# Gate scaling of gathered rows, order of the first routing, and order of the small table loads

**Profile.** The page is one execution under the profiler, slowest core; times in us unless marked ns, Lnnn a source line. Parts: engine busy times, 40 slices in busy tenths (PEclk is TensorE's granted clock), DMA queues, the critical chain, the costliest instruction groups (busy, mean ns, idle before and its releaser), DMA issues.

```text
span 492.1 us, 7949 instructions
## 1 busy us (share of the span) xinstructions
PE 479.3 (97%) x2975; PEld 413.9 (84%) x2976; DVE 248.8 (51%) x430; ACT 205.3 (42%) x340; POOL 51.3 (10%) x66
## 2 busy tenths in 40 slices
PE   7989999999999999999999999999999999999995
PEld 4777879998999999998888888888888888888883
DVE  7467857667446335346444455444444445444441
ACT  7445454424335244335343444433343544333431
POOL 2543620050000000000000000200000030000003
PEclk9999999999999999999999999999999999999999
DMA  7899699256222524333322222542222252310002
GB/s 238 252 353 301 179 321 348 90 174 211 87 85 87 172 85 147 109 121 106 116 87 85 87 85 88 178 150 100 85 87 86 85 172 92 125 40 3 0 0 87
DMA packets 46406, 65.24 MB, mean 133 GB/s; under 512 B 2721, under 2 KB 30498, under 8 KB 46370
## 3 DMA queue, kind: packets, MB, share of 16 engines
q1 hardware_dynamic: 37906, 54.92, 33.7%
q0 software_dynamic: 1920, 6.29, 3.7%
q10 hardware_dynamic: 6544, 3.54, 2.4%
HBM read 58.06 MB, written 6.29 MB: 131 GB/s over the span
## 4 chain that ended last, share of the span: by engine, by line
PE 87%; DMA 4%; DVE 4%; issue 1%; POOL 1%; ACT 1%; DVEq 0%; ACTq 0%; POOLq 0%
PE ps L1111 14%; PE ps L1143 13%; PE ps L1145 13%; PE ps L1113 13%; PE ps L1112 13%; PE ps L1144 13%; DMA kv_in<-in_kv 2%; PE ps L1081 2%; DMA rows<-x_scratch,ids 2%; PE ps L979 1%; PE ps L1010 1%; PE ps L990 1%; PE ps L1006 1%; DVE rows L659 1%; DMA lam_c<-in_lam 1%
## 5 line engine op out<-in xcount | busy, mean ns | idle before, releaser
L847 DVE TENSOR_TENSOR w_lo<-w_raw,w_hi 128x1024 fp32r<-128x1024 f32 x80 | 94.6, 1222 | 65.9 <-ACT w_hi L519 65.8
L1111 PE MATMUL ps<-x_hi,w_hi 128*128 128x512 f32 (+2 forms) x320 | 120.3, 376 | 1.9 <-DVE h_lo L877 1.1
L1113 PE MATMUL ps<-x_hi,w_lo 128*128 128x512 f32 (+2 forms) x320 | 119.2, 372 | 0.0
L1112 PE MATMUL ps<-x_lo,w_hi 128*128 128x512 f32 (+2 forms) x320 | 118.8, 371 | 0.0
L519 ACT ACTIVATE w_hi<-w_raw 128x1024 fp32r<-128x1024 f32 x80 | 80.5, 1052 | 53.3 <-PE ps L1145 51.0
L934 DVE SCALAR_TENSOR_TENSOR stage<-stage,ps 128x512 f32<-128x512 f32 x48 | 33.0, 687 | 101.2 <-ACT stage L610 100.2
L610 ACT ACTIVATE stage<-ps,half 128x512 f32<-128x512 f32 x48 | 33.1, 689 | 117.6 <-PE ps L1113 117.6
L1143 PE MATMUL ps<-w_hi,h_hi 128*128 128x512 f32 x192 | 75.9, 395 | 0.0
L1145 PE MATMUL ps<-w_hi,h_lo 128*128 128x512 f32 x192 | 75.4, 393 | 0.0
L1144 PE MATMUL ps<-w_lo,h_hi 128*128 128x512 f32 x192 | 74.7, 389 | 0.0
L1111 PEld LDWEIGHTS ps<-x_hi,w_hi 128*128 128x128 f32 x320 | 60.0, 188 | 10.5 <-issue 1.3
(11 more groups left out here) (140 smaller groups left out, 456.0 us busy)
## 6 DMA issues: line engine op xcount, KB each, us to landing
w_raw<-in_moe_w SPq DMA_DIRECT2D x32, 512.0 KB, 4.9
w_raw<-in_moe_w_in SPq DMA_DIRECT2D x24, 512.0 KB, 3.4
w_raw<-in_moe_w_out SPq DMA_DIRECT2D x24, 512.0 KB, 5.0
qk_in<-in_qk SPq DMA_DIRECT2D x16, 384.0 KB, 5.3
kv_in<-in_kv SPq DMA_DIRECT2D x15, 384.0 KB, 5.3
x_scratch<-stage ACTq DMA_DIRECT2D x16, 192.0 KB, 5.0
kv_in<-in_kv ACTq DMA_DIRECT2D x1, 384.0 KB, 3.7
mask<-powers SPq DMA_DIRECT2D x6, 64.0 KB, 4.7
```

The costliest lines, as they stand in the source:

```text
L847: dve.tensor_tensor(w_lo[p % 2][:, part, :], w_raw[p % 4][:, part, :], w_hi[p % 2][:, part, :].bitcast(F32), ALU.subtract).then_inc(s_wlo, 1)
L1111: pe.matmul(bank_out, sh_, mh_, start=(z == 0), stop=False)
L1112: pe.matmul(bank_out, sh_, ml_, start=False, stop=False)
L1113: ins = pe.matmul(bank_out, sl_, mh_, start=False, stop=(z == len(pairs) - 1))
```

**Old kernel.**

| what | value |
|---|---|
| time, median of 3 runs | 492.94 us (492.69 to 493.82) |
| the profiled execution, own time | 493.94 us |
| its span in the trace | 492.1 us |
| PE (TensorE matmuls) busy | 479.3 us, 97% |
| PEld (weight loads) busy | 413.9 us, 84% |
| DVE (VectorE) busy | 248.8 us, 51% |
| ACT (ScalarE) busy | 205.3 us, 42% |
| POOL (GpSimd) busy | 51.3 us, 10% |
| share of TensorE in the chain that ended last | 87% |
| share of DMA in that chain | 4% |

**Task.**

```python
# attention: q, k, v are 2 x 8 x 768 x 64, lam one decay per head
intra = (qb @ kb.T * Dmask) @ vb
out[block] = intra + (qb * lam_pow) @ kv_state
kv_state = lam_block * kv_state + (kb * rev_pow).T @ vb
# experts: x is 1536 x 512, w1 8 x 512 x 1024, w2 8 x 1024 x 512
logits = x @ w_gate + modality_bias[modality_id]
e_idx = argmax(logits, axis=1)
gate_w = softmax(logits)[arange(N), e_idx]
for e in range(8):
    h = maximum(x[e_idx == e] @ w1[e], 0)
    out[e_idx == e] = gate_w[e_idx == e, None] * (h @ w2[e])
# feed-forward: w_in 512 x 2048, w_out 2048 x 512
h = x @ w_in
return (h * clip(h + 3, 0, 6) / 6) @ w_out
```

**Patch.** The gate weight is no longer multiplied in by the transposing product. Before, the sorted gates were spread into a diagonal matrix for each tile (gate_diagonals) and the product of the gathered rows with it gave the scaled transpose. Now the sorted gates are copied out of PSUM (sorted_gates), VectorE multiplies each gathered tile in place by them (gated_rows), and TensorE transposes with the identity. The first batch's routing stands one step earlier in the queues, and the four tiles behind attention are taken in another order: tiles 0 and 1 in step 15, tiles 2 and 3 ahead of the last two steps' logits. In the load queue, the tables tbl, half and row stand behind the loads of step 6 (tbl) and of step 7 (half and row).

```diff
--- before.py
+++ after.py
@@ -104,7 +104,7 @@
         id_parts = sb("id_parts", [P, NTB, 2, NTB], BF16)
         gate_parts = sb("gate_parts", [P, NTB, 3, NTB], BF16)
         gate_rest = sb("gate_rest", [P, 2, NTB, NTB])
-        diag = sb("diag", [P, NTB, P])
+        gate_sorted = sb("gate_sorted", [P, NTB])
         ids = sb("ids", [P, NT], I32)
         out_ids = sb("out_ids", [P, NT], I32)
         gate = sb("gate", [P, NTB])
@@ -218,7 +218,8 @@
         s_til = sem("s_til")
         s_gate = sem("s_gate")
         s_gp = sem("s_gp")
-        s_diag = sem("s_diag")
+        s_sg = sem("s_sg")
+        s_gr = sem("s_gr")
         s_first = sem("s_first")
         s_col = sem("s_col")
         s_idp = sem("s_idp")
@@ -309,15 +310,19 @@
             sp.wait_ge(s_pw, 29)
             load_mask(4)
             load_mask(5)
-            sp.dma_start(tbl[:, :], tbl_in).then_inc(s_tbl, 16)
             load_kv(4)
             load_qk(5)
             load_kv(5)
+            load_qk(6)
             load_mask(6)
             load_mask(7)
+            load_kv(6)
+            sp.dma_start(tbl[:, :], tbl_in).then_inc(s_tbl, 16)
+            load_qk(7)
+            load_kv(7)
             sp.dma_start(half[:, :], half_in).then_inc(s_row, 16)
             sp.dma_start(row[:, :], row_in).then_inc(s_row, 16)
-            for n in range(6, NH):
+            for n in range(8, NH):
                 load_qk(n)
                 load_kv(n)
 
@@ -433,13 +438,15 @@
                 if n == 12:
                     token_parts(0)
                 if n == 13:
-                    sorted_gate_parts(0)
-                if n == 14:
                     stored_rows(0)
                     gather(0)
+                    sorted_gate_parts(0)
                     gather(1)
-            for t in range(2, NTB):
-                gather(t)
+                    gather(2)
+                if n == 14:
+                    gather(3)
+            gather(4)
+            gather(5)
             token_parts(1)
             stored_rows(1)
             gather(NTB)
@@ -546,16 +553,18 @@
                     decayed_keys(t + 1)
                 if 0 <= t - 1 < NH:
                     feature_rows(t - 1)
+                if t == NH:
+                    sorted_hi(2)
+                    sorted_hi(3)
                 if 0 <= t - 2 < NH:
                     token_rows(t - 2)
                     store_rows(t - 2)
                 if t == 11:
                     exponentials(0)
                 if t == NH - 1:
+                    sorted_hi(0)
+                    sorted_hi(1)
                     w_hi_part(0, 0, 0, 0)
-                if t >= NH:
-                    sorted_hi(2 * (t - NH))
-                    sorted_hi(2 * (t - NH) + 1)
             w_hi_part(0, 0, 0, 1)
             w_hi_part(0, 1, 0, 0)
 
@@ -761,12 +770,15 @@
                 link(dve.tensor_scalar(mx[:, :], mx[:, :], 1e-9, None, ALU.add))
                 dve.reciprocal(gate[:, :], mx[:, :]).then_inc(s_gate, 1)
 
-            def gate_diagonals(b):
-                wide = [P, NTB, P]
+            def sorted_gates(b):
                 dve.wait_ge(s_sid, 2 * b + 2)
-                dve.tensor_tensor(diag[:, :, :], ident.unsqueeze(1).to_broadcast(wide),
-                                  ps[:, BR, R_GATE:R_GATE + NTB].unsqueeze(2).to_broadcast(wide), ALU.mult)\
-                   .then_inc(s_diag, 1)
+                dve.tensor_copy(gate_sorted[:, :], ps[:, BR, R_GATE:R_GATE + NTB]).then_inc(s_sg, 1)
+                dve.wait_ge(s_sg, b + 1)
+
+            def gated_rows(t):
+                dve.wait_ge(s_srt[t % 4], 16 * (t // 4 + 1))
+                dve.tensor_scalar(rows[:, t % NTB, :], rows[:, t % NTB, :], gate_sorted[:, t % NTB:t % NTB + 1], None,
+                                  ALU.mult).then_inc(s_gr, 1)
 
             tri8 = row[0:1, R_TRI8:R_TRI8 + E * E].rearrange("p (a b) -> p a b", a=E)
             sidx = row[0:1, R_SIDX:R_SIDX + NALL * E].rearrange("p (s e) -> p s e", e=E)
@@ -823,8 +835,11 @@
 
             for t in range(NH):
                 masked_scores(t)
+                if t == NH - 1:
+                    gated_rows(0)
+                    gated_rows(1)
                 states(t)
-                if t == 6:
+                if t == 8:
                     token_biases()
                 if t == 9:
                     logit_rows(0)
@@ -832,14 +847,14 @@
                     expert_choice(0)
                 if t == 11:
                     positions(0)
+                    lanes(0)
                 if t == 12:
-                    lanes(0)
+                    token_ids(0)
                     gates(0)
-                if t == 13:
-                    token_ids(0)
                     expert_slots(0)
                     first_experts()
-            gate_diagonals(0)
+                if t == 14:
+                    sorted_gates(0)
 
             def w_lo_part(gp, p, part):
 
@@ -861,17 +876,23 @@
                 dve.tensor_tensor(x_lo[:, :, cols], ps[:, TB + t % 2, :].rearrange("p (c i) -> p c i", c=KC),
                                   x_hi[:, :, cols].bitcast(F32), ALU.subtract).then_inc(s_xl, 1)
 
-            w_lo_part(0, 0, 0)
             sorted_lo(0)
             sorted_lo(1)
-            logit_rows(1)
+            gated_rows(2)
+            gated_rows(3)
+            w_lo_part(0, 0, 0)
             sorted_lo(2)
             sorted_lo(3)
+            logit_rows(1)
+            gated_rows(4)
+            gated_rows(5)
             w_lo_part(0, 0, 1)
             w_lo_part(0, 1, 0)
 
             def slot(s, index=None):
                 for j in range(J1):
+                    if index == 1 and j < NTB:
+                        gated_rows(NTB + j)
 
                     dve.wait_ge(s_hhi, 8 * s + j + 1)
                     dve.scalar_tensor_tensor(h_lo[:, j % 4, 0:SLOT], ps[:, HB + j % 2, 0:SLOT], 0.0,
@@ -896,7 +917,7 @@
                         expert_columns(1)
                     if index == 0 and j == 7:
                         all_slots()
-                        gate_diagonals(1)
+                        sorted_gates(1)
                     if index == 1 and 1 <= j <= NTB:
                         sorted_lo(NTB + j - 1)
 
@@ -1073,13 +1094,11 @@
                 ins.then_inc(s_xt, 1)
 
             def sorted_transposes(t):
-                pe.wait_ge(s_diag, t // NTB + 1)
-                pe.wait_ge(s_srt[t % 4], 16 * (t // 4 + 1))
+                pe.wait_ge(s_gr, t + 1)
                 if t >= 2:
                     pe.wait_ge(s_xl, t - 1)
                 for c in range(KC):
-                    ins = pe.matmul(ps[:, TB + t % 2, c * P:(c + 1) * P], rows[:, t % NTB, c * P:(c + 1) * P],
-                                    diag[:, t % NTB, :], start=True, stop=True)
+                    ins = pe.transpose(ps[:, TB + t % 2, c * P:(c + 1) * P], rows[:, t % NTB, c * P:(c + 1) * P], ident)
                 ins.then_inc(s_st_t, 1)
 
             for t in range(NH + 2):
@@ -1092,18 +1111,21 @@
                     state_products(t)
                 if 0 <= t - 1 < NH:
                     outputs(t - 1)
+                if t == 11:
+                    prefix_sums(0)
+                if t == NH:
+                    sorted_transposes(2)
+                    sorted_transposes(3)
                 if 0 <= t - 2 < NH:
                     logits(t - 2)
                     token_transposes(t - 2)
-                if t == 11:
-                    prefix_sums(0)
+                if t == 12:
+                    sort_ids(0)
                 if t == 13:
-                    sort_ids(0)
-                if t == 14:
                     sort_gates(0)
-                if t >= NH:
-                    sorted_transposes(2 * (t - NH))
-                    sorted_transposes(2 * (t - NH) + 1)
+                if t == NH - 1:
+                    sorted_transposes(0)
+                    sorted_transposes(1)
 
             def product(bank_out, pairs):
```

**Effect.** The edit saved 0.98% of the run time.

The changed kernel took 489.15 us (median of 4 runs, 488.94 to 489.64) against 493.38 us for the kernel before in the same comparison (492.69 to 496.07): a ratio of 0.9902 (95% interval 0.9879 to 0.9926). The profiled execution took 488.99 us with a span of 487.2 us, 4.9 us less than the 492.1 us of before.

What follows compares the result with a forecast made beforehand. From about 29 us TensorE hardly idles, so time taken from its queue or waits comes off the end. Front -1.5, junction -1.8, transposes -2.0 and h_lo -0.4 sum to -5.7 us: 492.94 to 487.2 us, range 484.8 to 490.2.

Steps and rivals of the forecast that it cites:

- Transposes: Inside slots 0 and 1: transposes with the identity replace products with the diagonal, 0.25 us for each of eight tiles, about -2.0 us.
- Junction of attention and slot 0: Between attention and slot 0: routing one step earlier moves gathers forward two to three microseconds; net about -1.8 us.
- the stall of the gate sort behind a gather: At the junction, on GpSimd: the gate sort now follows a gather; with VectorE's earlier routing work, 1 us of new stall.
- Wait for h_lo ahead of slot 1: VectorE ahead of slot 1: diagonals leave the chain before the first h_lo, one scaling enters; about -0.4 us.
- Front: Start of kernel: step 6's loads ahead of the tables remove two TensorE waits and part of step 4's; about -1.5 us.
- The case against: VectorE's queue: twelve scalings wait for gathers, putting some 7 us on the path, about 494.5 us; slower by over 0.2%: 0.05.

**Why the prediction was right, and which of its terms were not.**

The main cause of the gain is the form of the transposing operation: a transpose with the identity occupies TensorE half as long as a full product (four take 0.44 us in place of 0.89 us, as four records in place of eight). With the changed kernel's transposes replaced by products with the identity, and nothing else, the time went from 489.15 us (488.83 us when run again) to 493.22 us, which is not to be told from the kernel before (ratio 0.9986, 0.9962 to 1.0011). From the start of step 8 of attention to the end, where two executions of the changed kernel agree within 0.04 us, the kernel takes 457.98 us with the products and 453.37 us with the transposes: 4.6 us, against 3.9 us that the whole change brings there (457.27 us before). All else in the change together loses 0.7 us behind step 8. The Trainium skill's page "Perfetto Trace Analysis" says, under "Transposes", that a logical transpose should be issued as a transpose and not as a standard matmul; the trace agrees, with 0.44 against 0.89 us for four.

The forecast was 487.2 us (484.8 to 490.2) as a sum of -5.7 us; measured were 489.15 us, -4.2 us by the medians and -4.9 us between the traces. The direction and the range were right, the split among the places was not. Behind step 8 the forecast gave -2.0 us to the transposes and -2.2 us to the other two places; the transposes gave -4.6 us and all else together lost 0.7 us. The two errors nearly cancel, so it is in part luck that the sum came as close as it did. Term by term:

- **Transposes, forecast -2.0 us for the eight tiles inside slots 0 and 1: measured -3.45 us.** That is what products in place of transposes cost from the first of these tiles to the end. The forecast took 0.64 us for four from a group of three in 0.48 us, which seems to carry a start (four behind an idle moment took 0.65 us); in a slot, between products, four take 0.44 us, 0.45 us less than the product with the diagonal. The other four tiles, behind attention, were given no term of their own; with products in place of transposes the stretch there is 1.16 us longer.
- **Junction of attention and slot 0, forecast -1.8 us: measured -0.5 us** (from step 8 to tile 4, the first gathered tile inside slot 0, 39.33 to 38.81 us), the 1.16 us of shorter transposes included. So without them it would have lost 0.6 us. The forecast had the stall of the gate sort behind a gather, 1 us for 1.11 us measured; putting the gate parts ahead of that gather took 1.1 us off the stretch (37.70 us). What it missed is a wait of 1.07 us for the scaled rows of tiles 2 and 3. The timeline below shows that VectorE's queue and not the gather made it. Moving the routing itself one step forward is worth 0.8 us: with the routing of before the stretch took 39.61 us. The forecast gave no cost to the scaling at this place. With the scaling and the transposes alone put into the kernel before, the stretch took 39.30 us, and with the loads and the token biases changed too 39.61 us, against 39.33 us before; so the scaling took back the 1.16 us of the shorter transposes there, some 1.1 to 1.4 us (an estimate), with a wait of 2.1 or 2.2 us for the rows of tiles 2 and 3.
- **Wait for h_lo ahead of slot 1, forecast -0.4 us: measured nothing.** The diagonals left the chain, and in place of 1.14 us for h_lo TensorE waits 1.19 us for the first scaled tile, whose scaling stands ahead of h_lo in VectorE's queue. From tile 4 to tile 7 the changed kernel is 1.19 us shorter than before, and the shorter transposes alone account for 1.24 us.
- **Front, forecast -1.5 us: -1.0 us between the two traces, likely but not settled to be the loads' order.** The waits for the queries of step 6 (0.47 us) and for the decayed keys of step 4 (0.58 us) went, that for the decayed keys of step 6 grew from 0.86 to 1.20 us although their load was issued 4.2 us earlier. The changed kernel with the old order lacked the first two waits as well in its trace, so the traces by themselves do not show the cause. The point at which step 8 starts moves from execution to execution, from 32.37 to 33.83 us in five traces with the new order and at 33.92, 34.83 and 37.18 us in three with the old. The changed kernel with the old order took 489.92 us (488.39 to 492.68), 0.8 and 1.1 us over the medians with the new; the intervals overlap. An estimate from the medians of one comparison (time, less the 1.8 us by which time exceeds span, less that kernel's traced stretch from step 8 to the end) puts the start of step 8 at 33.3, 33.4 and 33.8 us in three kernels with the new order (22 runs) and at 34.6 us in the kernel before and 34.7 us in the changed kernel with the old order (33 runs): about 1 us for the order, if the later stretch repeats in every run as it did in the traces.
- **The case against**, in which the twelve scalings at 0.6 us each stand on the path and make the kernel slower, came true in part: they take 0.48 us each, and only two of the waits for them reach TensorE, 2.3 us in all, where that case had 7 us.

Timeline of the kernel after, around the tiles behind attention (start, length, engine, line, operation, idle before), and the first tile of slot 1.

```profile
56.08 0.60 PE L1085 MATMUL ps<-gate_parts,in_lane 128*128 128x6 bf16 x18 [1.11 <-POOL gate_parts L419]
...
59.62 0.98 POOL L430 DMA_INDIRECT rows<-x_scratch,ids  x1 [0.16 <-issue]
...
65.03 1.29 DVE L876 TENSOR_TENSOR x_lo<-ps,x_hi 128x512 fp32r<-128x512 f32 x2 [1.40 <-ACT x_hi L513]
...
66.24 0.87 DVE L780 TENSOR_SCALAR rows<-rows,gate_sorted 128x512 f32<-128x512 f32 x2
...
66.77 1.09 PE L1101 MATMUL ps<-cst,rows 128*128 128x128 f32 x8 [1.07 <-DVE rows L780]
...
113.27 0.65 PE L1101 MATMUL ps<-cst,rows 128*128 128x128 f32 x4 [1.19 <-DVE rows L780]
```

All gathers of that kernel, from issue to landing:

```profile
DMA to landing us min/median/max: 3.3/4.0/5.6
```

The gather of tile 3 is issued at 59.62 us and has landed by 65.2 us at the latest (59.62 + 5.6). The scalings of tiles 2 and 3 start at 66.24 us, without a pause behind the low parts of tiles 0 and 1 (x_lo), for which VectorE itself had waited 1.40 us on ScalarE: the queue's order, not the data, held them.

Left open: what the load order is worth exactly, and why the scaling and the transposes put alone into the kernel before (492.53 us, ratio 0.9961) show the 3.45 us behind step 8 but lose 2.35 us of it again in the front of the traced execution, 0.88 us of it by later keys and 1.47 us at a lower clock behind the wait for them.

**What to carry to other kernels.**

When TensorE is full, look for products whose moving operand is the identity or a diagonal: give the scaling to an engine with room and issue a transpose, and take its price from a group that runs between other products, not from one that starts behind a pause. The scaling then stands in another engine's queue, and its place there decides whether it is free: here two of twelve places were not, and 1.1 us more hung on one small chain that stood behind a gather. Where the start of a kernel varies with its loads by more than the effect, compare stretches from a point behind it.

**What the runs showed of the hardware.**

- **The front takes a different time in each execution.** The same kernel started step 8 at 33.83 us in one trace and at 32.37 us in the other, and then took 453.37 and 453.33 us. The issue of one load from the same queue (half) took between 0.44 and 2.07 us in five traces with the new order and 0.96, 3.11 and 3.55 us in three with the old.
- **One wait of 2.23 us in the front was followed by a lower clock.** In the kernel with scaling and transposes alone the granted clock was 0.93 from 28 to 30 us, where TensorE was busy for 0.21 us, and then 0.50 (1.2 GHz) from 30 to 32 us and 0.72 up to 34 us, with TensorE busy throughout; from 34 us it was 1.00 again. In the trace of before, with waits of 0.47 and 0.86 us at the same place, it stayed at 1.00. In the kernel with the routing of before it stayed at 1.00 from 65 to 69 us, around a wait of 2.21 us that ended at 67.71 us, so the length of one wait does not tell by itself whether the clock falls. The Trainium skill's page "TensorE: Matmul & The Clock Gate", under "What's actually happening", gives 1.2 GHz as the idle level; the 0.50 agrees.
- **A transpose's weight load is shorter too:** 140 ns for the gathered tile's 128x128 as against 191 ns when it is the operand of a product (means over the loads of the transposing line), and the twelve tiles take 48 such loads in place of 96.
